# A fused attention-and-two-MLP kernel: K and Q held whole in SBUF, a finer end of the norms, and a new order of the weight preparation

**Trace summary.** How to read it: one execution, slowest core, us unless ns; L and a number is a source line. 1 busy time by engine, 2 the same in 40 slices (tenths; PEclk the granted TensorE clock), 3 DMA queues, 4 the chain that set the end, 5 groups by cost and what they waited for, 6 DMA issues and landing times.

```text
span 1097.8 us, 13494 instructions
## 1 busy us (share of the span) xinstructions
PE 1056.4 (96%) x4584; PEld 868.1 (79%) x4584; DVE 807.7 (74%) x1276; ACT 672.9 (61%) x1178; POOL 0.9 (0%) x8
## 2 busy tenths in 40 slices
PE   7995899999999999999899999999999999999998
PEld 6844688888888888888787777888888888888887
DVE  3567776776776777767887887887887877777665
ACT  4455555665655556556565766766766766766655
POOL 0000000000000000000000000000000000000000
PEclk9976899999999999999999999999999999999999
DMA  7821110010010010010120210010010010000000
GB/s 253 278 96 29 29 39 11 28 39 21 19 39 33 7 36 39 1 58 1 59 77 20 75 59 1 39 39 1 39 39 1 39 37 1 39 1 1 39 1 37
DMA packets 20405, 46.62 MB, mean 42 GB/s; under 512 B 1776, under 2 KB 11120, under 8 KB 20080
## 3 DMA queue, kind: packets, MB, share of 16 engines
q1 hardware_dynamic: 20336, 45.75, 12.3%
HBM read 33.29 MB, written 12.45 MB: 42 GB/s over the span
## 4 chain that ended last, share of the span: by engine, by line
PE 86%; DVE 6%; ACT 3%; DMA 2%; issue 2%; SPq 0%; DVEq 0%; ACTq 0%
PE sums L799 14%; PE sums L801 14%; PE sums L800 14%; PE bank_x L774 8%; PE bank_x L776 7%; PE bank_x L775 7%; PE bank_y L774 4%; PE bank_y L775 4%; PE bank_y L776 4%; PE sums L736 3%; PE bank_z L774 2%; PE bank_z L775 2%; PE bank_z L776 2%; ACT fa_hi L329 1%; DVE fa_lo L551 1%
## 5 line engine op out<-in xcount | busy, mean ns | idle before, releaser
L377 ACT ACTIVATE g_hi<-work 128x512 fp32r<-128x512 f32 (+1 forms) x384 | 235.7, 625 | 156.3 <-DVE work L582 134.7
L594 DVE SCALAR_TENSOR_TENSOR g_lo<-work,g_hi 128x512 fp32r<-128x512 f32 (+1 forms) x384 | 261.7, 682 | 57.7 <-ACT g_hi L377 52.5
L799 PE MATMUL sums<-g_hi,wo_hi 128*128 128x512 f32 (+1 forms) x768 | 298.1, 388 | 0.0
L800 PE MATMUL sums<-g_lo,wo_hi 128*128 128x512 f32 (+1 forms) x768 | 298.0, 388 | 0.0
L801 PE MATMUL sums<-g_hi,wo_lo 128*128 128x512 f32 (+1 forms) x768 | 297.9, 388 | 0.0
L774 PE MATMUL bank_x<-xf_hi,fa_hi 128*128 128x512 f32 (+1 forms) x384 | 152.4, 397 | 27.8 <-DVE work L570 23.1
L367 ACT ACTIVATE work<-work 128x512 f32<-128x512 f32 (+1 forms) x144 | 90.4, 629 | 141.1 <-DVE work L570 96.9
L799 PEld LDWEIGHTS sums<-g_hi,wo_hi 128*128 128x128 f32 x768 | 144.6, 188 | 29.3 <-DVE g_lo L594 0.5
L800 PEld LDWEIGHTS sums<-g_lo,wo_hi 128*128 128x128 f32 x768 | 144.4, 188 | 29.0
L801 PEld LDWEIGHTS sums<-g_hi,wo_lo 128*128 128x128 f32 x768 | 144.4, 188 | 29.0
L776 PE MATMUL bank_x<-xf_hi,fa_lo 128*128 128x512 f32 (+1 forms) x384 | 150.7, 392 | 0.0
(11 more groups left out here) (89 smaller groups left out, 1071.6 us busy)
## 6 DMA issues: line engine op xcount, KB each, us to landing
work<-k SPq DMA_DIRECT2D x10, 512.0 KB, 3.9
work<-q SPq DMA_DIRECT2D x10, 512.0 KB, 4.7
work<-vT SPq DMA_DIRECT2D x5, 1024.0 KB, 5.1
yT<-work SPq DMA_DIRECT2D x10, 512.0 KB, 2.6
work<-yT SPq DMA_DIRECT2D x5, 1024.0 KB, 5.2
outT<-work SPq DMA_DIRECT2D x10, 512.0 KB, 2.6
work<-w_out SPq DMA_DIRECT2D x16, 256.0 KB, 3.1
work<-w_in SPq DMA_DIRECT2D x2, 1024.0 KB, 5.9
```

The source lines that it names most:

```text
L377: nc.scalar.activation(g_hi[:, kk, 0:w], gate_t[:, kk, 0:w], ACT.Copy, scale=(1.0 if n < HALF_N else 1.0 / 6.0)).then_inc(g_hi_ready[kk], 1)
L594: nc.vector.scalar_tensor_tensor(out=g_lo[:, kk, 0:w], in0=gate_t[:, kk, 0:w], scalar=(1.0 if n < HALF_N else 1.0 / 6.0), in1=g_hi[:, kk, ...
L799: nc.tensor.matmul(out, w_hi, a_hi, start=first, stop=False)
L800: nc.tensor.matmul(out, w_hi, a_lo, start=False, stop=False)
```

**Timings so far.**

| what | us |
|---|---|
| time, median of 3 (lowest, highest) | 1097.08 (1095.89, 1100.52) |
| the profiled execution: its own time, its span | 1099.62, 1097.8 |
| PE busy | 1056.4 (96%) |
| PE weight load busy (beside the matmuls) | 868.1 (79%) |
| DVE busy | 807.7 (74%) |
| ACT busy | 672.9 (61%) |
| DVE gate of 128x512 (line 582), mean of one | 0.686 |
| DVE split of a gated tile (line 594), mean of one | 0.682 |
| ACT rounding of a gated tile (line 377), mean of one | 0.625 |
| DMA moved over the span | 46.62 MB, 42 GB/s on average |

**Computes.**

```python
qn = q / (norm(q, axis=1) + 1e-6);  kn = k / (norm(k, axis=1) + 1e-6)   # norms over the tokens
a  = softmax(kn.T @ qn / tau)                                            # 256 x 256
x  = v @ a                                                               # 6080 x 256
h1 = x @ w_in;   y   = (max(h1, 0) ** 2) @ w_out                         # layer 1
h2 = y @ w_in2;  out = (h2 * clip(h2 + 3, 0, 6) / 6) @ w_out2            # layer 2
```

**Modification.**

- K and Q lie whole in SBUF, in memory that the weight tiles, the odd spans' operands and the gated tiles use later. Their loads, and those of v, w_in1 and w_out1, are all issued at the start without a wait. The last chunks come in seven smaller pieces, the 64 left-over tokens ahead of them.
- The sums of squares are folded by two VectorE additions, so that 4 matmuls in place of 16 make the norms, and these stand three rows before the end of the scores. ScalarE copies the finished scores out of PSUM; q's norms are read from PSUM directly.
- Layer 1's weights: stages go from 3 to 6 buffers, all of w_out1 has a place of its own, three groups are prepared before step 0 and one in each of steps 0 to 4. The second span's operands are made in steps 5 to 7, since they overlie that memory.
- Layer 2's weights are prepared one group a step: the forms in steps 41 to 48, the split of the w_out tile one step later, and the operand splits of the span around them are spread over its eight steps.
- In layer 1 the gate of tile K22 moves from VectorE (one operation) to ScalarE (Relu, then Square), in all 48 steps.

```diff
...
-    SLOTS = 3
-    SLOT = 2 * GROUP * C
...
+    CHUNK = 2 * GROUP * C
+    WHOLE = 9
+    PIECES = ((9, 0, 2), (9, 2, 2), (10, 0, 2), (10, 2, 2), (11, 0, 1), (11, 1, 1), (11, 2, 1))
+    NORM_PIECE = 4
+    REST_AT = (11, 3)
+    REST_ITEM = 2 * (WHOLE - 1)
+    PIECE_ITEM = REST_ITEM + 1
+    ITEMS = PIECE_ITEM + len(PIECES)
...
-    STAGES = 3
-    PRE_FORMS = 4
-    WPREP_AT = {42: 0, 43: 1, 45: 2, 47: 3, 48: 4, 50: 5, 51: 6, 53: 7}
+    STAGES = 6
+    FORMS_AT = {**{n: 3 + n for n in range(5)}, **{41 + g: STEPS + g for g in range(STEPS)}}
+    WO_AT = {0: (1,), 1: (2, 3), 2: (4,), 3: (5,), 4: (6, 7), **{42 + g: (STEPS + g,) for g in range(STEPS)}}
 
...
+        with nc.sbuf_tensor("early", [P, 66 * W], f32) as early:
+            chunks = early[:, 0:KQ_LOADS * CHUNK].rearrange("p (k s r c) -> p k s r c", k=KQ_LOADS, s=2, r=GROUP)
+            wo1_raw = early[:, 48 * W:56 * W].rearrange("p (g f n) -> p g f n", g=STEPS, f=2)
+            sq = early[:, 58 * W:62 * W].rearrange("p (i n) -> p i n", i=2)
+            ssum = early[:, 62 * W:66 * W].rearrange("p (s r c) -> p s r c", s=2, r=GROUP)
+            early_stage = [early[:, a * W:(a + 2) * W].rearrange("p (j n) -> p j n", j=8) for a in (44, 46, 56)]
         fa_hi, fa_lo = sb("fa_hi", [P, STEPS, FORMS, P], f32r), sb("fa_lo", [P, STEPS, FORMS, P], f32r)
...
 
         eT = sb("eT", [P, CB, C])
...
+            def load_rows(c, r, rows, loaded):
+                src = slice(c * GROUP + r, c * GROUP + r + rows)
+                sp.dma_start(chunks[:, c, 0, r:r + rows, :], k_rows[:, src, :]).then_inc(loaded, 16)
+                sp.dma_start(chunks[:, c, 1, r:r + rows, :], q_rows[:, src, :]).then_inc(loaded, 16)
...
-            for c in range(KQ_LOADS):
-                if c >= SLOTS:
-                    slot_free(c - SLOTS)
...
+            for r in range(GROUP):
+                load_rows(0, r, 1, row_loaded[r])
+            for c in range(1, WHOLE):
+                load_rows(c, 0, GROUP, chunk_loaded[c])
                 if c == 1:
                     sp.dma_start(tau_t[:, :], tau.partition_broadcast(P)).then_inc(tau_loaded, 16)
-            slot_free(KQ_LOADS - 3)
+            for side, src in ((0, k), (1, q)):
+                sp.dma_start(chunks[0:REST, REST_AT[0], side, REST_AT[1], :], src[ROWS * P:TOKENS, :]).then_inc(rest_loaded, 16)
+            for i, (c, r, rows) in enumerate(PIECES):
+                load_rows(c, r, rows, piece_loaded[i])
             load_x(0)
-            slot_free(KQ_LOADS - 2)
-            sp.dma_start(wi1_raw[:, 0, :], w_in1[0:P, :]).then_inc(wi1_loaded, 16)
-            slot_free(KQ_LOADS - 1)
-            sp.dma_start(wi1_raw[:, 1, :], w_in1[P:C, :]).then_inc(wi1_loaded, 16)
-            load_wo(0)
+            for b in range(STEPS // 2):
+                cols = slice(b * W, (b + 1) * W)
+                sp.dma_start(wi1_raw[:, :, cols], w_in1[:, cols].rearrange("(i p) n -> p i n", p=P)).then_inc(wi1_loaded[b], 16)
+            for b in range(STEPS // 2):
+                sp.dma_start(wo1_raw[:, 2 * b:2 * b + 2],
+                             w_out1[2 * b * C:2 * (b + 1) * C, :].rearrange("(g f p) n -> p g f n", p=P, f=2)).then_inc(wo1_loaded[b], 16)
             load_x(1)
-            for i in range(1, STEPS):
-                load_wo(i)
             for s in range(SPANS):
...
                 wait(act, u_done[7], STEPS * (s - 1))
-                nc.scalar.activation(xf_hi[:, s % 2, j, 0:w], src, ACT.Copy).then_inc(x_hi_ready, 1)
+                if s == 1 and j == B11:
+                    act.wait_ge(fa_ready, STEPS)
+                    act.wait_ge(wo_ready, STEPS)
+                nc.scalar.activation(xf_hi[s % 2][:, j, 0:w], src, ACT.Copy).then_inc(x_hi_ready, 1)
...
+            def square(n, kk, w):
+                act.wait_ge(relu_ready[kk], n + 1)
+                wait(act, g_ready[kk], n)
+                nc.scalar.activation(gate_t[:, kk, 0:w], relu_t[:, 0 if kk == K22 else 1, 0:w],
+                                     ACT.Square).then_inc(gate_ready[kk], 1)
 
...
+            for m in range(CB):
+                nc.scalar.activation(raw[:, m, :], score_ps[m], ACT.Copy).then_inc(raw_ready, 1)
             for m in range(CB):
                 act.wait_ge(max_ready, m + 1)
                 nc.scalar.activation(expd[:, m, :], scores[:, m, :], ACT.Exp, bias=neg_max[:, m:m + 1],
@@ -422,23 +421,23 @@
...
             stage_aw(0)
             stage_aw(1)
-            stage_aw(2)
             round_forms(0)
             round_wo(0)
+            stage_aw(2)
             stage_aw(3)
             round_forms(1)
             stage_aw(4)
+            stage_aw(5)
             round_forms(2)
-            round_wo(1)
-            stage_aw(5)
-            round_forms(3)
             stage_aw(6)
 
             X_AT = {0: (B11,), 1: (B21, T1), 2: (T2,), 3: (T3, B22), 4: (T4,)}
+            X_FIRST = {5: (B11, B21, T1), 6: (T2, T3, B22), 7: (T4,)}
+            X_CHANGE = {0: (B11,), 1: (B21,), 2: (T1,), 3: (T2,), 4: (T3,), 5: (B22,), 6: (T4,)}
             for n in range(N):
                 s, g = divmod(n, STEPS)
                 w = half(s)
@@ -447,28 +446,22 @@
                 snap1(n, w)
                 if n > 0:
                     if n - 1 < HALF_N:
-                        square21(n - 1, w_prev)
+                        square(n - 1, K21, w_prev)
                     round_g(n - 1, K21, w_prev)
                 if second:
...
-                    round_forms(PRE_FORMS + 2 * n + 1)
-                    round_wo(3 + 2 * n)
-                elif n < 4:
-                    round_wo(4 + n)
+                if n == 0:
+                    stage_aw(7)
+                for i in WO_AT.get(n, ()):
+                    round_wo(i)
+                if n in FORMS_AT:
+                    round_forms(FORMS_AT[n])
                 if s + 1 < SPANS:
-                    for j in X_AT.get(g, ()):
+                    for j in (X_FIRST if s == 0 else X_CHANGE if s == PAIRS - 1 else X_AT).get(g, ()):
                         round_x(s + 1, j)
...
+                    relu(n, K22, w)
+                    square(n, K22, w)
                     round_g(n, K22, w)
...
+                if i == REST_ITEM:
+                    dve.wait_ge(square_added, i)
+                    nc.vector.tensor_tensor(ssum[:, :, 0:2, :], ssum[:, :, 0:2, :], ssum[:, :, 2:4, :],
+                                            ALU.add).then_inc(sums_folded, 1)
+                    dve.wait_ge(sums_folded, 1)
+                if i == PIECE_ITEM + 4:
+                    dve.wait_ge(square_added, i)
+                    nc.vector.tensor_tensor(ssum[:, :, 0, :], ssum[:, :, 0, :], ssum[:, :, 1, :],
+                                            ALU.add).then_inc(sums_folded, 1)
+                    dve.wait_ge(sums_folded, 2)
+                dve.wait_ge(squared, i + 1)
+                wait(dve, square_added, i if i > REST_ITEM else i - 1 if i < REST_ITEM else 0)
+                if i < REST_ITEM:
...
-            sum_forms(4)
-            rest_forms(3)
 
             X_AT = {0: ((add_x, T1), (add_x, T3)), 1: ((add_x, T2), (rest_x, B11)), 2: ((rest_x, B21), (rest_x, T1)),
                     3: ((add_x, T4), (rest_x, T2)), 4: ((rest_x, T3), (rest_x, B22)), 5: ((rest_x, T4),)}
+            X_FIRST = {5: ((add_x, T1), (add_x, T3), (rest_x, B11), (rest_x, B21)),
+                       6: ((add_x, T2), (rest_x, T1), (rest_x, T2), (rest_x, T3)),
+                       7: ((add_x, T4), (rest_x, B22), (rest_x, T4))}
+            X_CHANGE = {0: ((add_x, T1), (add_x, T3), (add_x, T2), (rest_x, B11)), 1: ((rest_x, B21),),
+                        2: ((rest_x, T1),), 3: ((rest_x, T2),), 4: ((rest_x, T3),), 5: ((rest_x, B22),),
+                        6: ((add_x, T4),), 7: ((rest_x, T4),)}
             for n in range(N):
                 s, g = divmod(n, STEPS)
                 w = half(s)
@@ -671,25 +683,21 @@
                 gate(n, K11, w)
                 if n > 0:
                     rest_g(n - 1, K21, w_prev)
+                if n in FORMS_AT:
+                    sum_forms(FORMS_AT[n])
                 rest_g(n, K11, w)
-                if n < 2:
...
-                    rest_wo(3 + 2 * n)
-                elif n < 4:
-                    rest_wo(4 + n)
-                if s + 1 < SPANS:
-                    for piece, j in X_AT.get(g, ()):
+                for i in WO_AT.get(n, ()):
+                    rest_wo(i)
+                if n in FORMS_AT:
+                    rest_forms(FORMS_AT[n])
+                x_pieces = (X_FIRST if s == 0 else X_CHANGE if s == PAIRS - 1 else X_AT).get(g, ()) if s + 1 < SPANS else ()
+                if n not in FORMS_AT:
+                    for piece, j in x_pieces:
                         piece(s + 1, j)
-                if n in WPREP_AT:
-                    sum_forms(STEPS + WPREP_AT[n])
...
                     gate(n, K22, w)
@@ -697,7 +705,6 @@
                     gate(n, K21, w)
                     rest_g(n, K22, w)
...
```

(110 more changed lines are left out.)

132 lines of the change are left out of this document (49 added, 83 removed).

**Outcome.** New time over old: 0.9625, so faster.

The kernel takes 1056.35 us (median of 4, 1055.18 to 1058.98) against 1097.52 us (median of 4, 1095.89 to 1100.52) before: ratio 0.9625, 95% interval 0.9596 to 0.9655. The change saves 41.2 us; 22 us were forecast (1075, range 1067 to 1086). The profiled execution took 1057.45 us, its span is 1055.7 us.

A forecast was written before the change was run, and what follows sets the result against it. PE was taken to set the pace in most of both layers, with gains only where it is not full: 1097 less 19 us at the start and 4 us at the change of layers gives 1074; likeliest 1075 us, range 1067 to 1086.

The forecast's parts named there:

- the start: Before the steps are in stride: early loads, shorter norms and spread weight preparation were to save 19 us together.
- the change of layers: Where layer 1 gives way to layer 2: PE's 10.3 us of waiting for DVE was to shrink by 4 us.
- the sum of 19 us: Start: 11 us sooner at step 0's snapshot, plus another 8 us from there to late in step 1.
- the scores' end at 54 us: Start: scores end near 54 us; after some 5.5 us of softmax the w_in product starts near 59.5, 6 us sooner.
- 0.23 us a score matmul: Start, scores: 44 rows of 4 matmul records at 0.23 us each (29.34 / 128) take about 40 us.
- The early issue of the loads: Start: with all loads issued early, the 44 score rows behind the first chunk take about 40 us.
- The estimate of 15 us to the first snapshot: From the w_in product to step 0: preparing three groups instead of four takes 15 us, so the snapshot comes at 75.
- 21 us were forecast: Step 0's snapshot to late in step 1: about 21 us instead of 29, with one weight group a step.
- one gate less and the spread of the splits: Change of layers: one DVE gate less (0.69 us) each step and spread operand splits halve PE's 10.3 us wait, saving 4 us.
- DVE's work: First steps: with one weight group each, DVE has 9 to 10 us of work a step against PE's 10.2.
- The feared loss: Layer 1: the gate's longer ACT path makes PE wait 0.6 us in 48 steps, 29 us, giving 1103 us; slower 0.03.

**Why the kernel became 41 us faster, and the prediction fell short.**

The prediction had the direction and both places right (the start, and the change of layers), but forecast 22 us for 41.2. DVE makes one addition for tile K22 in each of the 96 steps; its start in step 2, 40 or 54 is the mark from which the shares below are read, in one traced execution of each kernel.

**Main cause one, the start: 27.7 us by step 2, of which 19 were forecast.** 9.4 us of it lie ahead of the w_in product (the attention matrix times w_in1), 18.3 us between it and step 2's K22 addition (61.8 us before, 43.5 after). With five parts of the start undone together (old pace of the K and Q loads, 16 norm matmuls for 4, old order of layer 1's preparation, w_out1 through one reloaded buffer, three stage buffers for six) the kernel took 1080.41 us, 24 us of the 41 given back; by that trace step 2 came 19.8 us later. The failed step here is the sum of 19 us: it stopped at step 1, and it left out the half clock. Some 1.5 to 1.9 us of the 27.7 can be luck of the two traced executions, of which only the one before had 3.4 us at half clock ahead of 18 us.
- *Ahead of the w_in product.* The prediction put the scores' end at 54 us and the product at 59.5; they came at 51.7 and 55.8. Its 0.23 us a score matmul was too long: the stretch that it was read from held 3.4 us at half clock, and after the change it was 0.22 (32.60 us for 148). The softmax to the product took 4.1 us, not 5.5. The norm matmuls went from 5.42 to 0.95 us; with the norms alone back at 16 matmuls the scores ended 3.5 us later and the kernel took 1062.78 us. The early issue of the loads, which the prediction named first, is worth little in time: with the loads at the old pace it took 1058.44 us, 2.1 more and not clear of the scatter, although the product began 5.0 us later in its trace. That execution, at a mean granted clock of 1.000, took 5.1 us more than the changed kernel's at the same (1060.29 against 1055.18 us). Nor did w_in cost much before, though the chain shows 4.92 us of its transfer: PE's softmax transposes ended at 65.03 us, and it waited 0.16 us for w_in. With the five parts undone the product began at 60.5 us, so 4.7 of the 9.4 us were not assigned.
- *From the product to step 0.* The estimate of 15 us to the first snapshot (the first copy of a product out of PSUM) was about right: it took 16.4 (55.8 to 72.2).
- *Steps 0 to 2.* From the first snapshot to step 1's K22 addition 21 us were forecast and 17.4 measured; and the prediction stopped there, though the kernel before lost until step 2, which gave another 2.1 us. From the product to step 2, the old order of preparation alone gave back 4.6 us (1062.82 us in all); the reload of w_out1's buffer, the pace and the norms on top another 6.0; three stage buffers for six 4.4 more. That is 15.0 of the 18.3 us; the other 3.3 us were not assigned. The reload was never undone alone.
- *The clock.* The prediction's sum has no term for the half clock. Before, three stretches at half clock lay between 52 and 121 us (17.0, 17.1 and 6.8 us), after only two of 3.4 us. PE was busy for 28.1 us in the three; an estimate, taking the same matmuls to need half of that at full clock, puts the loss at 14 us, against 3.4 after. The two in the steps came behind idle time (PE was busy for 3.85 of the 7.1 us ahead of the one, 4.21 of the 6.8 us ahead of the other); with the five parts undone stretches of 17.0 and 6.8 us in the first steps came back, and with the old order alone one of 10.2. So these go with the waits, and their share was not measured apart. The first did not come behind idle time (PE was busy for 39.70 of the 40.53 us ahead of it) and stays open.

**Main cause two, the change of layers: 14.7 us, of which 4 were forecast.** The failed step is that PE waits 10.3 us for DVE there, and that one gate less and the spread of the splits take off half. It failed in size and in cause. From step 40 to step 54, before and after (us, then PE, PEld, DVE, ACT, POOL busy, PEclk, DMA share, GB/s):

```profile
514.28:669.76 155.48, 143.78 (x632) 118.64 (x631) 125.41 (x215) 99.44 (x175) 0.00 (x0) 0.99 0.16 51
```

```profile
486.88:627.69 140.81, 140.40 (x631) 117.37 (x630) 119.22 (x205) 106.72 (x191) 0.00 (x0) 1.00 0.18 56
```

- In size: PE waited 11.7 us in this stretch (the 10.3 ended at 660 us and left out one wait of 1.2 us), and what was left of it is 0.3 us, not half. PE's matmuls themselves took 3.4 us longer before (143.78 us busy against 140.40 for as many): there were 3.4 us at half clock among them, and the first matmul behind each of the eight waits for DVE took 0.48 to 0.50 us in place of 0.38.
- In cause: the gate's move gave nothing that can be measured. With that gate back on DVE the kernel took 1057.58 us against 1056.35, and the change of layers 0.3 us more. With the preparation's schedule put back it took 1072.46 us, 15.8 us more there. With only the order within DVE's and ACT's queues put back, groups in their new steps, it took 1070.68 us, 14.0 us more there; with only the steps and loads put back, in the new order, 1059.16 us, 1.4 us more there. So it is the order: what stands ahead of the addition that PE waits for. DVE was not short of time: in the slow order it was busy for 111.5 of 143 us, in the fast one for 111.7 of 130.8. The two queues' orders were not put back one at a time.

The prediction counted DVE's work (9 to 10 us of a step against PE's 10.2 at the start, one operation fewer at the change). What decided was where that work stood: in a step of the slow order 4.25 us of split, preparation and idle time stood right ahead of the addition, 1.02 us of it waiting for ACT to round what DVE had just summed; in the same step of the fast order it was 1.85 us.

The feared loss did not come: the longer path of the gate through ACT costs PE nothing (300.00 of 300 us busy from 200 to 500 us). It is of no measurable use either.

**What to carry to other kernels.**

When the engine that sets the pace waits for a helper that is 78% busy (111.5 of 143 us here), look at the order in the helper's queue before taking work off it: put the operation that is waited for ahead of what is not, and start the producer of a round trip to another engine (here the sums that ACT rounds) at least one operation earlier than its result is needed. Size a loss by the spacing of one operation that comes once a step, over the whole stretch; the listed waits were 11.7 us here where 14.7 were lost, the rest being slower matmuls. Undo the parts of a bundle one at a time: here one of them (the gate) was worth nothing that could be measured, and the one named first (the early issue of the loads) 2 us in the median.

**What the runs showed of the hardware.**

Two half-clock stretches of the kernel before (columns as above; a granted clock of 0.50 is 1.2 GHz, of 1.00 is 2.4 GHz), and the stretch between them:

```profile
52.60:69.60 17.00, 14.51 (x39) 9.22 (x39) 9.32 (x26) 8.24 (x18) 0.00 (x0) 0.50 0.29 103
69.60:86.70 17.10, 13.85 (x37) 6.64 (x35) 11.29 (x28) 10.23 (x20) 0.00 (x0) 1.00 0.30 92
86.70:103.80 17.10, 8.71 (x19) 5.92 (x20) 12.34 (x23) 8.84 (x17) 0.00 (x0) 0.50 0.10 31
```

The first has PE busy for 85% of it, and for all of its first 7.59 us (52.60 to 60.19), and the clock was still at half: it had fallen 1.7 us after the one-column norm matmuls began, and stayed low through the last scores, the softmax and the first 4.4 us of the w_in product. With the norms made long in the changed kernel only stretches of 3.4 us came, so what kept it low for 17 us stays open. The Trainium skill, in "TensorE: Matmul & The Clock Gate", Part 1, says that "the default state is throttled, and activity releases the throttle"; the stretch at 86.7, with PE busy for 8.71 of 17.10 us, agrees, while by busy time the first, with 14.51 of 17.00, does not.

A stretch of 3.4 us at half clock between 11 and 18 us came in some traced executions and not in others, of kernels whose code is the same up to there; where it came, with layer 2's old preparation and with layer 1's old order, the scores ended 1.5 and 1.9 us later than in the changed kernel (51.7 us), and in another trace without it they ended at 50.9. Start milestones of single profiled executions are not to be compared more finely than that.

With all loads queued ahead, the DMA engines moved 378 GB/s from 20 to 40 us, against 302 in the kernel before, and PE was busy for 20.00 of these 20 us in both. With only the pace of the loads put back it was 270 GB/s, and PE was busy for 18.03 us.
